# Attention score tiles with the bank's turn between them, one-column small operations, held weight splits and P times V in one piece

### What is the reference?

```python
scores = scale * q @ k.T                       # per head, 576 x 576
scores = where(scores >= max(scores) - tau, scores, -1e6)
attn = exp(scores - max(scores));  attn = attn / (sum(attn) + 1e-9)
x = (attn @ v) laid out as (B*S, H*D)
h = x @ w1_in;  g = h if h >= 1 else 0 if h <= -1 else (h + 1)**2 / 4;  x = g @ w1_out
h = x @ w2_in;  out = (h - tanh(h)) @ w2_out
```

### Which lines change?

P times V of a group (five key blocks, two heads) is issued in one step instead of two, `copy_o` follows at the same step but after the turned tiles' copies; the first visit moves between the scores of the step's two tiles, on ScalarE ahead of the exponentials; threshold, guard and inverse are one-column operations, one for each tile, the guard with a constant; GpSimd normalises a tile as its own inverse is there; and at the layers' turn GpSimd holds chunks 11 to 15 until the next input tile is split.

```diff
@@ -40,7 +40,7 @@
     LEAD = 14
     SPLIT_AHEAD = 13
     DRAIN = 12
-    PIECE_AT = {0: (0, (0, 1, 2)), 2: (0, (3, 4)), 5: (1, (0, 1, 2)), 7: (1, (3, 4))}
+    PIECE_AT = {0: (0, (0, 1, 2, 3, 4)), 7: (1, (0, 1, 2, 3, 4))}
 
 
     KD = DM // P
@@ -54,6 +54,7 @@
 
     HIDDEN_STEP, ACT_STEP = (7, 8, 9, 10), (8, 9)
     HIGH_AT = 3
+    LAST_SPLITS = 11
     LATE = 8
     NOB = 4
     OB = TILE // NOB
@@ -87,8 +88,7 @@
         row_inv = sb(ctx, "row_inv", [P, 4])
         neg_one = sb(ctx, "neg_one", [P, 1])
         half_col = sb(ctx, "half_col", [P, 1])
-        tau_two = sb(ctx, "tau_two", [P, 2])
-        tiny_two = sb(ctx, "tiny_two", [P, 2])
+        tau_eff = sb(ctx, "tau_eff", [P, 1])
         x_halves = sb(ctx, "x_halves", [P, 2, KD, TILE], F32R)
         mid = sb(ctx, "mid", [P, 2, TILE])
         act_out = sb(ctx, "act_out", [P, 2, TILE])
@@ -141,6 +141,7 @@
         thresh_done = sem("thresh_done")
         exp_done = sem("exp_done")
         mask_done = sem("mask_done")
+        guard_done = sem("guard_done")
         inv_done = sem("inv_done")
         rem_doubled = sem("rem_doubled")
         norm_done = sem("norm_done")
@@ -363,8 +364,7 @@
         def _(pool):
             def normalise(b, t):
                 n = TPB * b + t
-                if t % 2 == 0:
-                    wait_apart(pool, inv_done, n + 2, pool_passed)
+                wait_apart(pool, inv_done, n + 1, pool_passed)
                 inv = row_inv[:, t % 4:t % 4 + 1]
                 if t % TPP == 8:
 
@@ -401,6 +401,9 @@
                     if m >= NC:
 
                         pool.wait_ge(chunk_done, NC * (NT - 1) + c + 1)
+                        if c == LAST_SPLITS:
+
+                            pool.wait_ge(x_ready, KD * NT + KD)
 
                     if m == EARLY:
                         pool.wait_ge(prep_turned, 8 * NPAIR)
@@ -568,17 +571,17 @@
 
             def step(b, j):
                 t0 = 2 * j - LEAD
+                visit(b, [t for t in (t0 - 6, t0 - 5) if t % TPP == 8 and tile_lives(b, t)], t0)
                 for t in (t0, t0 + 1):
                     if tile_lives(b, t):
                         exponent(b, t)
-                for t in (t0, t0 + 1):
-                    u = t // TPP - 1
-                    if pair_lives(b, u) and t % TPP in (2, 7):
-                        copy_o(b, u, (2, 7).index(t % TPP))
-                visit(b, [t for t in (t0 - 6, t0 - 5) if t % TPP == 8 and tile_lives(b, t)], t0)
                 for t in (t0 - 4, t0 - 3):
                     if tile_lives(b, t):
                         copy_main(b, t)
+                for t in (t0, t0 + 1):
+                    u = t // TPP - 1
+                    if pair_lives(b, u) and t % TPP in PIECE_AT:
+                        copy_o(b, u, (0, 7).index(t % TPP))
                 visit(b, [t for t in (t0 - 4, t0 - 3) if t % TPP in (1, 3, 5, 7)
                           and tile_lives(b, t)], t0 + 1)
                 if known(b) and b == B and j in ACT_STEP:
@@ -586,7 +589,7 @@
 
             for x in range(4):
                 first_high(x)
-            act.wait_ge(tau_steps, 4)
+            act.wait_ge(tau_steps, 3)
             for y in range(8):
                 stack(0, 0, y, True)
             attention_steps(act, step)
@@ -651,18 +654,16 @@
             nc.vector.memset(v_keys[0:REM, :, 1, 4, :], 0.0).then_inc(padded, 1)
             nc.vector.memset(neg_one[:], -1.0)
             nc.vector.memset(half_col[:], 0.5)
-            nc.vector.memset(tiny_two[:], 1e-9)
 
             dve.wait_ge(tau_loaded, 16)
             nc.vector.tensor_scalar(tau_big[:], tau_col[:], 0.0, 3e38, ALU.is_lt,
                                     ALU.mult).then_inc(tau_steps, 1)
             dve.wait_ge(tau_steps, 1)
-            for two in range(2):
-                nc.vector.tensor_tensor(tau_two[:, two:two + 1], tau_col[:], tau_big[:],
-                                        ALU.add).then_inc(tau_steps, 1)
+            nc.vector.tensor_tensor(tau_eff[:], tau_col[:], tau_big[:], ALU.add).then_inc(
+                tau_steps, 1)
             nc.vector.tensor_scalar(q_scale[:], tau_col[:], 0.0, SCALE, ALU.is_ge,
                                     ALU.mult).then_inc(tau_steps, 1)
-            dve.wait_ge(tau_steps, 4)
+            dve.wait_ge(tau_steps, 3)
 
             for x in range(4):
                 which, head = (1, 1, 0, 0)[x], x % 2
@@ -679,10 +680,10 @@
                                         ALU.max, negate=True).then_inc(max_done, 1)
 
             def threshold(b, t):
-                n, at = TPB * b + t, slice(t % 4, t % 4 + 2)
-                dve.wait_ge(max_done, n + 2)
-                nc.vector.scalar_tensor_tensor(thresh[:, at], neg_max[:, at], -1.0, tau_two[:],
-                                               ALU.mult, ALU.subtract).then_inc(thresh_done, 2)
+                n, at = TPB * b + t, slice(t % 4, t % 4 + 1)
+                dve.wait_ge(max_done, n + 1)
+                nc.vector.scalar_tensor_tensor(thresh[:, at], neg_max[:, at], -1.0, tau_eff[:],
+                                               ALU.mult, ALU.subtract).then_inc(thresh_done, 1)
 
             def mask(b, t):
                 n, at = TPB * b + t, slice(t % 4, t % 4 + 1)
@@ -696,14 +697,17 @@
                     thresh[:, at], expd[:, t % 2, :].rearrange("p (b c) -> p b c", b=2),
                     ALU.is_ge, ALU.mult, accum_out=row_sum[:, at]).then_inc(mask_done, 1)
 
-            def invert_sums(b, t):
-                n, at = TPB * b + t, slice(t % 4, t % 4 + 2)
-                dve.wait_ge(mask_done, n + 2)
-                nc.vector.tensor_tensor(row_sum[:, at], row_sum[:, at], tiny_two[:],
-                                        ALU.add).then_inc(inv_done, 1)
-                dve.wait_ge(inv_done, n + 1)
-                if positive(n - 2):
-                    dve.wait_ge(norm_done, n - 2)
+            def guard_sum(b, t):
+                n, at = TPB * b + t, slice(t % 4, t % 4 + 1)
+                dve.wait_ge(mask_done, n + 1)
+                nc.vector.tensor_scalar(row_sum[:, at], row_sum[:, at], 1e-9, None,
+                                        ALU.add).then_inc(guard_done, 1)
+
+            def invert_sum(b, t):
+                n, at = TPB * b + t, slice(t % 4, t % 4 + 1)
+                dve.wait_ge(guard_done, n + 1)
+                if positive(n - 3):
+                    dve.wait_ge(norm_done, n - 3)
                 nc.vector.reciprocal(row_inv[:, at], row_sum[:, at]).then_inc(inv_done, 1)
 
             def g_chunk(layer, tau_, c, width):
@@ -737,9 +741,13 @@
                     row_max(b, t0)
                     row_max(b, t0 + 1)
                     threshold(b, t0)
+                    threshold(b, t0 + 1)
                     mask(b, t0)
                     mask(b, t0 + 1)
-                    invert_sums(b, t0)
+                    guard_sum(b, t0)
+                    guard_sum(b, t0 + 1)
+                    invert_sum(b, t0)
+                    invert_sum(b, t0 + 1)
                 if known(b) and b == B and j in ACT_STEP:
                     g_chunk(0, 0, ACT_STEP.index(j), TILE)
 
@@ -970,12 +978,13 @@
 
             def step(b, j):
                 t0 = 2 * j - LEAD
-                for t in (t0, t0 + 1):
-                    if tile_lives(b, t):
-                        scores(b, t)
+                if tile_lives(b, t0):
+                    scores(b, t0)
+                visit(b, [t for t in (t0 - 6, t0 - 5) if t % TPP == 8 and tile_lives(b, t)], t0)
+                if tile_lives(b, t0):
+                    scores(b, t0 + 1)
                 for t in (t0, t0 + 1):
                     attend(b, t)
-                visit(b, [t for t in (t0 - 6, t0 - 5) if t % TPP == 8 and tile_lives(b, t)], t0)
                 for t in (t0 - 4, t0 - 3):
                     if tile_lives(b, t):
                         turn_main(b, t)
```

### Where does the old version spend its time?

How to read it: one execution, slowest core, us unless ns; L and a number is a source line. 1 busy time by engine, 2 the same in 40 slices (tenths; PEclk the granted TensorE clock), 3 DMA queues, 4 the chain that set the end, 5 groups by cost and what they waited for, 6 DMA issues and landing times.

```text
span 1165.5 us, 17483 instructions
## 1 busy us (share of the span) xinstructions
PE 1128.0 (97%) x6304; PEld 974.2 (84%) x6304; DVE 664.6 (57%) x1268; ACT 435.1 (37%) x827; POOL 324.9 (28%) x379
## 2 busy tenths in 40 slices
PE   5999999999999999999999999899999999999997
PEld 4777777777678888888888899788888888888996
DVE  4888888888857554554544588633433434334331
ACT  4777877787744332232232322111111210210211
POOL 4867676667675200000000088500000000000000
PEclk9999999999999999999999999899999999999999
DMA  6344333433234000000000023100000000000101
GB/s 133 91 97 82 73 71 83 83 72 77 53 102 133 1 1 1 1 1 1 1 1 1 2 91 109 55 1 1 12 22 1 20 15 1 26 8 1 33 1 32
DMA packets 85632, 46.18 MB, mean 40 GB/s; under 512 B 58672, under 2 KB 75056, under 8 KB 85552
## 3 DMA queue, kind: packets, MB, share of 16 engines
q1 hardware_dynamic: 85552, 45.10, 15.9%
HBM read 30.93 MB, written 4.72 MB: 31 GB/s over the span
## 4 chain that ended last, share of the span: by engine, by line
PE 88%; DVE 7%; ACT 2%; issue 2%; DMA 1%; SPq 0%; DVEq 0%; ACTq 0%
PE ps_h L938 34%; PE ps_y L955 34%; PE ps_scores L833 6%; PE ps_o L917 6%; DVE neg_max L678 4%; PE ps_pt L847 3%; PE ps_rem L804 2%; PE ps_rem L852 1%; DVE prob L694 1%; PE ps_out L967 1%; ACT expd L506 1%; ACT k_stack L486 1%; DVE thresh L684 1%; DVE row_sum L702 0%; DMA k_stack<-k_stack 0%
## 5 line engine op out<-in xcount | busy, mean ns | idle before, releaser
L938 PE MATMUL ps_h<-x_halves,w_late 128*128 128x464 f32 (+1 forms) x1440 | 320.2, 371 | 0.0
L955 PE MATMUL ps_y<-g_hi,w_late 128*128 128x464 f32 (+1 forms) x960 | 296.9, 372 | 0.0
L938 PEld LDWEIGHTS ps_h<-x_halves,w_late 128*128 128x128 f32 x1440 | 270.2, 188 | 30.9
L955 PEld LDWEIGHTS ps_y<-g_hi,w_late 128*128 128x128 f32 x960 | 181.1, 189 | 20.3
L955 PE MATMUL ps_y<-g_lo,w_late 128*128 128x464 f32 (+1 forms) x480 | 178.6, 372 | 0.0
L556 ACT ACTIVATE act_out<-ps_h 128x464 f32<-128x464 f32 (+1 forms) x80 | 44.5, 556 | 338.6 <-PE ps_h L938 338.6
L722 DVE TENSOR_TENSOR act_out<-ps_h,act_out 128x464 f32<-128x464 f32 (+1 forms) x80 | 51.0, 638 | 154.8 <-ACT act_out L556 154.8
L728 DVE CAST g_hi<-act_out 128x464 fp32r<-128x464 f32 (+1 forms) x160 | 76.6, 479 | 100.3 <-PE ps_y L955 96.7
L376 POOL TENSOR_SCALAR prob<-prob,row_inv 128x576 f32<-128x576 f32 x144 | 106.2, 749 | 84.6 <-DVE row_inv L707 81.0
L731 DVE TENSOR_TENSOR g_lo<-act_out,g_hi 128x464 fp32r<-128x464 f32 (+1 forms) x160 | 125.7, 785 | 5.5
L549 ACT ACTIVATE act_out<-ps_h,neg_one 128x464 f32<-128x464 f32 (+1 forms) x80 | 51.7, 646 | 201.0 <-PE ps_h L938 201.0
(11 more groups left out here) (79 smaller groups left out, 1402.1 us busy)
## 6 DMA issues: line engine op xcount, KB each, us to landing
k_stack<-k_stack SPq DMA_DIRECT2D x32, 288.0 KB, 3.9
w_raw<-in_moe_w_in_dram SPq DMA_DIRECT2D x24, 256.0 KB, 2.8
w_raw<-in_moe_w_out_dram SPq DMA_DIRECT2D x24, 256.0 KB, 3.0
qk_raw<-in_q_dram SPq DMA_DIRECT2D x15, 288.0 KB, 3.9
qk_raw<-in_k_dram SPq DMA_DIRECT2D x15, 288.0 KB, 4.7
v_keys<-in_v_dram SPq DMA_DIRECT2D x32, 128.0 KB, 2.3
out_dram<-out_rows_sb SPq DMA_DIRECT2D x16, 232.0 KB
w_raw_late<-in_moe_w_in_dram SPq DMA_DIRECT2D x8, 256.0 KB, 5.1
```

What stands on the lines that cost most here:

```text
L938: last = nc.tensor.matmul(ps_h[:, c % 2, 0:width], w_in_block(w, c, kt), x_halves[:, x, kt, 0:width], start=kt == 0 and (w, x) == (0, 0), ...
L955: last = nc.tensor.matmul(ps_y[:, j, 0:width], w_out_block(w, c, j), (g_hi, g_lo)[g][:, c % 2, 0:width], start=c == 0 and (w, g) == (0, 0) ...
```

### How long did it take before?

| what | value |
|---|---|
| time, median of 3 runs | 1167.0 us (1166.77 to 1167.17) |
| the profiled execution: time, span | 1167.33 us, 1165.5 us |
| TensorE busy, 100 to 300 us | 97.12 and 97.98 us of each 100 |
| VectorE busy, 100 to 300 us | 86.68 and 87.65 us of each 100 |
| steps of two tiles, 100 to 300 us | 46 thresholds, one a step: 200 / 46 = 4.35 us a step |
| threshold, L684, two columns, 100 to 300 us | 46 times, mean 371 ns |
| sums plus 1e-9, L702, two columns, 100 to 300 us | 46 times, mean 269 ns |
| granted TensorE clock, 700 to 740 and 740 to 1166 us | 1.00 and 0.99 of full speed |

### What happened to the run time?

The kernel now needs 3.5% more time.

| kernel | median us | against the kernel before | 95% interval |
|---|---|---|---|
| before, same chip | 1167.09 | 1 | |
| changed | 1207.85 (1205.81 to 1210.04) | 1.0347 | 1.0327 to 1.0368 |

The changed kernel is 40.8 us slower, outside the forecast range. Its profiled execution took 1205.81 us, with a span of 1204.0 us. The last masked product of the attention was done at 373.1 us, against 328.7 us before, so the attention lost 44.4 us; the stretch behind it fell from 836.8 to 830.9 us. That stretch still holds the last products of P times V, which ended 18.1 us behind the last mask, against 14.9 us before; from the end of those products on, 9.1 us were won (821.9 to 812.8 us).

A forecast was written before the change was run, and what follows sets the result against it. Attention was taken as bound by almost equally loaded TensorE and VectorE, the latter through score banks its masks free. Terms +20 - 3 - 7 gave +10 us: 1177 us, 8 in 10 between 1160 and 1192.

The forecast's parts named there:

- one-column operations: VectorE in attention: may escape waits beside GpSimd; with the moved turn 3 us won, three more small operations eating part.
- held splits: At the layers' turn: VectorE finishes the input halves sooner, TensorE's 5.25 us idle time shrinks; 7 us won.
- P times V in one piece: Attention: four of nine steps get long, five fall back on VectorE; 2.7 us per nine steps, about 20 us lost.
- five light: Attention steps without P times V: TensorE needs 2.9 us, VectorE's 3.6 us closes each; 18 us in nine steps.
- four heavy: Attention steps with P times V: about 5.9, 5.4, 5.9 and 5.4 us of TensorE, 22.6 us, plus 1.2 us for longer scores.
- VectorE's round: Attention: two maxima, thresholds, two masks and sums set the other limit; a step VectorE closed took 3.64 us.
- two longer groups of scores: Attention, nine steps: longer scores of two steps add 1.2 us to TensorE's time.
- turn between the score tiles: Attention: frees the shared bank earlier; with one-column operations a few us where VectorE closes the step, 3 us won.

### Why the direction was right and the size wrong

The main cause of the outcome is that two parts of the change each made the attention's step longer, by about the same amount. With only the one-column operations and the held splits kept, the kernel took 1157.5 us; P times V in one piece added 22.0 us to that, the turn at the shared bank between the score tiles 24.7 us, and both together 50.4 us, which is the measured 1207.85 us. (The turn is the group of small transposes into the shared bank `ps_rem`.) The 1157.5 us hold the gain of the held splits, which alone took the kernel before from 1167.6 to 1158.9 us, 8.7 us.

The attention's steps come in nines, four with a piece of P times V (heavy) and five without (light). Counted from the first scores of one step to those of the next, as the mean of six such nines in each profile, in us:

| nine steps | five light | four heavy | together |
|---|---|---|---|
| forecast | 18.0 | 23.8 | 41.8 |
| changed kernel | 21.4 | 23.9 | 45.3 |
| changed kernel, turn back behind both scores | 19.0 | 22.4 | 41.4 |
| changed kernel, ScalarE empties the shared bank first | 18.7 | 23.5 | 42.2 |

- **P times V in one piece: the mechanism right, the size right with some luck.** The forecast had four of nine steps heavy and five falling back on VectorE's round, 20 us in all; with the turn where it was before, it was worth 22.0 us. In that kernel nine steps took 41.4 us where 41.8 were forecast, but the heavy ones took 1.4 us less and the light ones 1.0 us more than forecast, so two errors nearly cancelled. (The forecast also took 1.2 us for two longer groups of scores; by the rows it read, 1.97 against 1.10 us, it is 1.7 us.) TensorE has nothing to do ahead of time in a light step, because the score banks wait for the masks, and VectorE has nothing in a heavy one: its waits for scores rose from 17.8 to 73.0 us in the changed kernel.
- **The turn between the score tiles: the step that failed, wrong in sign.** The forecast counted it as a gain ("frees the shared bank earlier", a few us with the small operations), and so took a light step for VectorE's round alone, 3.6 us. The move put the turn, and the turn's wait for ScalarE, in front of the second scores, so that a light step became a chain through both engines: scores, wait, turn, scores, second maximum, masks. In one light step of the changed kernel's profile, which took 4.20 us, TensorE stood 0.43 us there until ScalarE had stacked the last visit's columns, the second scores started 1.58 us behind the first, and VectorE stood 0.67 us between its two maxima. With the turn back behind both scores two light rounds took 3.61 and 3.72 us and the kernel 1179.5 us, 28.4 us less, which is nearly all of the 30.8 us between the forecast 1177 and the measured 1207.85 us. By the table the move cost 2.3 us in the five light steps and 1.6 us more in the four heavy ones; that the heavy ones of the changed kernel took 23.9 us, as forecast, is luck, for the forecast had no such wait in them.
- **Why the turn cost so much: the wait in front of the scores, more than the place.** With ScalarE emptying the bank ahead of its copies, and nothing else changed, the time fell from 1207.85 to 1185.65 us and the light steps to 18.7 us in nine, although the turn was still between the score tiles. The length of the wait alone decides nothing: with the turn back behind both scores TensorE waited longer at the bank, 31.7 against 19.2 us in 290 us of each profile, and the kernel was faster, because no scores of the step stood behind the wait. In the kernel with P times V in four pieces a pair and the turn between the tiles, emptying the bank first gave 13.9 us (1182.1 to 1168.2 us), and 10.7 us stayed against the 1157.5 us of the kernel with neither. So in the light steps the wait explains the loss; where TensorE closes the step, a part of it belongs to the place of the turn or to ScalarE's new order, and this stays open.
- **The one-column operations: nothing that can be measured.** They were expected to win a little or to lose a little; with them the kernel took 1157.5 us, without them 1158.9 us, with overlapping intervals.
- **The held splits: right, a little undersized.** 7 us forecast, 8.7 us measured when added alone: TensorE's wait of 5.25 us at the turn between the layers went, and its granted clock, 0.62 over the 7.1 us behind that wait, was 1.00 there.

### What carries over to other kernels?

When two engines are nearly equally loaded and neither can run ahead of the other, work that sits evenly in every step must not be gathered: each step costs the longer of the two, and the short steps cannot lend their time. When an instruction is moved forward in an in-order queue, ask first what it waits for, and what now stands behind that wait; here waits of some 0.4 us for a third engine were moved from behind the scores to a place between them, and every nine steps paid 3.9 us for it. If such a move is wanted, the engine that frees the buffer has to be moved with it.

### What did the runs show of the hardware?

- One column instead of two did not keep VectorE's threshold clear of GpSimd; reading one tensor instead of two went with a guard (the addition of 1e-9 to the row sum) that never waited. The threshold reads two tensors from SBUF in both kernels: its longest was 1126 ns before and 1090 ns after, where the shortest were 160 and 145 ns. The guard read two tensors before (longest 1187 ns) and one tensor and a constant after (longest 155 ns), although 28 of its 144 executions lay wholly inside a GpSimd instruction. The Trainium skill, page "SBUF — State Buffer", section "Who interferes with whom", states that a VectorE instruction with two SBUF inputs contends with a GpSimd instruction that reads SBUF, and that one with at most one input, outside the two-port modes, does not; these durations agree with it. In the kernel with P times V in four pieces and the turn between the tiles, the timeline shows such a wait of a threshold end with GpSimd's subtraction (two thresholds, 1.01 us together):

```profile
202.19 1.00 POOL L389 TENSOR_TENSOR qk_halves<-qk_raw,qk_halves 96x384 f32<-96x384 f32 x1
202.27 1.01 DVE L685 SCALAR_TENSOR_TENSOR thresh<-neg_max,tau_eff 128x1 f32<-128x1 f32 x2
```

- Beside GpSimd's weight splits at the layers' turn, two subtractions of 128 x 464 on VectorE, with two inputs from SBUF, took 3.00 us, and 1.20 us without them; they lie on the chain of waits to TensorE's next product.
- A TensorE wait cost more than its length: holding the splits, which removed a wait of 5.25 us, won 8.7 us. After the 5.25 us wait the granted clock averaged 0.62 over the next 7.1 us (the levels are 1.2 and 2.4 GHz), and 22 matmuls were recorded there; without the wait it stayed at 1.00 and 35 were.
